# Chunk 2 of the second MLP's input product in seven half-width products, with its output pieces moved into the next pair

### Which function is being tuned?

```python
x = bucket_attention(q, k, v, proj)          # 2 x 8 heads, 768 positions, 64 wide -> 1536 tokens x 512
h = x @ w_in0                                # 512 -> 2048
g = (a0 + a1*h + a2*h**2 + a3*h**3) / (1 + abs(b0)*abs(h) + abs(b1)*h**2 + 1e-6)
x = g @ w_out0                               # 2048 -> 512
h = x @ w_in1                                # the second MLP: 512 -> 2048
g = h * clip(h + 3, 0, 6) / 6
out = g @ w_out1                             # 2048 -> 512
```

### What does the change do?

From the second pair on, the two plain products of chunk 2 become seven products of half chunks (256 columns, two 128-row steps), by the same scheme as chunks 0 and 1. The sums of chunk 2's inputs (`t2`) are made once, by GpSimd and ScalarE, during pairs 0 and 1. The four half accumulators share the two banks of the plain products; VectorE clears one half of each pair's first bank ahead of the next pair. The chunk 2 pieces of a pair move behind the seven full-width products of the next pair; pieces of chunk 0 are put between the half products. ScalarE splits the output weights later in the pair. Gates 4 and 5 use the buffers of gates 0 and 1. Cut to its core:

```diff
-        gate = t_abs + t_den + t_num
+        gate = t_abs + t_den + t_abs
@@ GpSimd
-            for p in range(BLOCKS):
+            lower_back(0)
+            pool.wait_ge(y_free, 4 + CHUNKS * KT)
+            combine2(t2_block(0), hi2(0, 1), hi2(0, 0), ALU.subtract, 0)
+            combine2(t2_block(0), t2_block(0), lo2(0, 1), ALU.add, 1)
+            combine2(t2_block(0), t2_block(0), lo2(0, 0), ALU.subtract, 2)
+            combine2(t2_block(1), hi2(1, 1), t2_block(0), ALU.subtract, 3)
+            combine2(t2_block(1), t2_block(1), lo2(1, 1), ALU.add, 4)
+            sum_weights(1)
+            lower_pair(1)
+            lower_t2(0)
+            pool.wait_ge(t2_lo_made, 1)
+            combine2(t2_block(2), t2_block(1), hi2(0, 0), ALU.subtract, 5)
+            combine2(t2_block(2), t2_block(2), lo2(0, 0), ALU.subtract, 6)
+            lower_t2(1)
+            pool.wait_ge(t2_lo_made, 2)
+            combine2(t2_block(3), hi2(1, 0), t2_block(1), ALU.subtract, 7)
+            combine2(t2_block(3), t2_block(3), lo2(1, 0), ALU.add, 8)
+            for p in range(1, BLOCKS):
                 lower_back(p)
                 if p + 1 < BLOCKS:
                     sum_weights(p + 1)
+                    if p == 1:
+                        lower_t2(2)
+                        lower_t2(3)
                     lower_pair(p + 1)
@@ ScalarE, rest_of_block
                 copy(acc_c[:, :], acc_b[:, :], p, SIX)
+                upper_back(p)
...
                 upper_u(p, 3)
+                if p >= 1:
+                    if p == 1:
+                        upper_t2(2)
+                        upper_t2(3)
+                    if p + 1 < BLOCKS:
+                        upper_pair(p + 1, 0, 1)
+                    copy(half_b, half_a, p, ONE2)
+                    copy(s5[:, 0:PART], half_c, p, FIVE2)
+                    if p + 1 < BLOCKS:
+                        upper_pair(p + 1, 2)
+                    act.wait_ge(copied, copies(p, 5))
+                    copy(half_c, half_b, p, SIX2)
                 relu(p, 4)
                 upper_u(p, 4)
                 relu(p, 5)
                 upper_u(p, 5)
-                if p + 1 < BLOCKS:
-                    upper_pair(p + 1)
+                if p == 0:
+                    upper_pair(1, 0, 1, 2)
+                    upper_t2(0)
+                    upper_t2(1)
@@ VectorE
+            def zero(p):
+                if p + 1 < BLOCKS:
+                    dve.wait_ge(gate_made, GATES * p + 5)
+                    nc.vector.memset(half_a, 0.0).then_inc(zeroed, 1)
@@ block_of_pair
-                if p >= 1:
-                    add_pieces(p - 1, 10, 11)
...
                 gates(p, 2)
+                if p >= 1:
+                    add_pieces(p - 1, 8)
                 lower_u(p, 1)
                 gates(p, 3)
+                if p >= 1:
+                    add_pieces(p - 1, 9)
                 lower_u(p, 2)
                 lower_u(p, 3)
...
+                if p >= 1:
+                    add_pieces(p - 1, 10, 11)
+                    add_pieces(p, 0, 1, 2)
+                    combine(half_d, SEVEN2, half_c, p, 5)
+                    add_pieces(p, 3)
+                    combine(half_b, THREE2, half_b, p, 5)
+                    gates(p, 4)
+                    zero(p)
+                    add_pieces(p, 4)
+                    gates(p, 5)
+                    lower_u(p, 4)
+                    add_pieces(p, 5)
+                    lower_u(p, 5)
+                    add_pieces(p, 6, 7)
@@ TensorE
+            def later_chunk2(p):
+                pieces(p - 1, 2, 0, 1, 2, 3)
+                pe.wait_ge(zeroed, p)
+                product(p, half_a, 0, *half(0, 0), start=False)
+                pieces(p, 0, 0)
+                if p == 1:
+                    pe.wait_ge(t2_lo_made, 4)
+                product(p, half_c, 4, *sum2(0))
+                pieces(p, 0, 1)
+                pe.wait_ge(copied, copies(p, 4))
+                product(p, half_b, 5, *sum2(1), start=False)
+                pieces(p, 0, 2)
+                pe.wait_ge(copied, copies(p, 6))
+                product(p, half_a, 1, *half(1, 0), start=False)
+                product(p, half_c, 6, *sum2(2), start=False)
+                pieces(p, 0, 3)
+                product(p, half_b, 7, *half(1, 1), start=False)
+                pe.wait_ge(summed, sums(p, 3))
+                product(p, half_c, 3, *sum2(3), start=False)
                 pieces(p, 1, 0, 1, 2, 3)
-                pieces(p, 2, 0, 1)
...
-            for p in range(BLOCKS):
-                if p >= 1:
-                    product_one(p)
-                    product_five(p)
-                    pieces(p - 1, 2, 2, 3)
+            block_of_pair(0)
+            first_chunk2()
+            for p in range(1, BLOCKS):
+                product_one(p)
+                product_five(p)
                 block_of_pair(p)
-            pieces(BLOCKS - 1, 2, 2, 3)
+                later_chunk2(p)
+            pieces(BLOCKS - 1, 2, 0, 1, 2, 3)
```

More of the change, by code:

```diff
@@ L144, in bucket_attention_and_two_mlps @@
         t_den = [sb(f"t_den{j}", [P, CHUNK]) for j in range(2)]
-        t_num = [sb(f"t_num{j}", [P, CHUNK]) for j in range(2)]
+        numer = ExitStack()
+        with numer:
+            t_num = [sb(f"t_num{j}", [P, CHUNK], F32, numer) for j in range(2)]
+            numer.pop_all().close()
+        t2_third = sb("t2_third", [P, 2, 2, P * 2], F32R)
         g_hi = [sb(f"g_hi{j}", [P, CHUNK], F32R) for j in range(2)]
@@ L181, in bucket_attention_and_two_mlps @@
         PIECES = 4 * CHUNKS
-        PRODUCTS = 9
-        ONE, FIVE, SIX, TWO, SEVEN, THREE, FOUR, PLAIN1, PLAIN2 = range(1, PRODUCTS + 1)
+        PART = CHUNK // 2
+        ONE, FIVE, SIX, TWO, SEVEN, THREE, FOUR, PLAIN1, PLAIN2 = range(1, 10)
+        ONE2, FIVE2, SIX2, TWO2, SEVEN2, THREE2, FOUR2 = range(8, 15)
         PARTS = 5
@@ L186, in bucket_attention_and_two_mlps @@
         plain = (r_ps[1], y_ps[3])
+        half_a, half_b = plain[0][:, 0:PART], plain[0][:, PART:CHUNK]
+        half_c, half_d = plain[1][:, 0:PART], plain[1][:, PART:CHUNK]
         gate_src = (acc_a, c22, acc_b, acc_c, plain[0], plain[1])
@@ L258, in bucket_attention_and_two_mlps @@
         u_lo_made = sem("u_lo_made")
+        t2_summed = sem("t2_summed")
+        t2_hi_made = sem("t2_hi_made")
+        t2_lo_made = sem("t2_lo_made")
+        zeroed = sem("zeroed")
         piece_done = sem("piece_done")
@@ L303, in t_block, with x_half, t2_block, t2 @@
             return t_sum[:, k % 2, :, :]
+        def x_half(x, k, half):
+            at = CHUNK * 2 + PART * half
+            return x[:, 2 * k:2 * k + 2, at:at + PART]
+        def t2_block(k):
+            return t_sum[:, k % 2, 1, :].rearrange("p (k n) -> p k n", k=2)
+        def t2(k, s):
+            if k == 2:
+                return t2_third[:, s, :, :]
+            at = (CHUNK, CHUNK + PART, None, CHUNK * 2 + PART)[k]
+            return (x_hi, x_lo)[s][:, 0:2, at:at + PART]
+        def prod(p, some):
+            return 14 * p - 5 * (p >= 1) + some
+        def copies(p, some):
+            return 6 * p - 3 * (p >= 1) + some
+        def sums(p, some):
+            return 4 * p - 2 * (p >= 1) + some
         def output_complete(engine, passes, d):
@@ L566, in _, with combine2, lower_t2, hi2 @@
             lower_pair(0)
-            for p in range(BLOCKS):
+            def combine2(dst, x, y, op, count):
+                pool.wait_ge(t2_summed, count)
+                nc.gpsimd.tensor_tensor(dst, x, y, op).then_inc(t2_summed, 1)
+            def lower_t2(k):
+                pool.wait_ge(t2_hi_made, k + 1)
+                nc.gpsimd.tensor_tensor(t2(k, 1), t2_block(k), t2(k, 0).bitcast(F32), ALU.subtract)\
+                    .then_inc(t2_lo_made, 1)
+            def hi2(k, half):
+                return x_half(x_hi, k, half).bitcast(F32)
+            def lo2(k, half):
+                return x_half(x_lo, k, half).bitcast(F32)
+            lower_back(0)
[16 more added lines that the diff above has]
+            for p in range(1, BLOCKS):
                 lower_back(p)
@@ L705, in upper_t, with upper_pair @@
                 nc.scalar.activation(t_hi[:, k, :, :], t_block(k), ACT.Copy).then_inc(t_hi_made, 1)
-            def upper_pair(p):
+            def upper_pair(p, *some):
                 to = w_two[p % 2]
@@ L711, in upper_pair @@
                     act.wait_ge(y_done, 2 * FT + 7)
-                for j, src in enumerate((w_raw[0][:, :], w_raw[1][:, :], w_sum[:, :, :].rearrange("p s n -> p (s n)"))):
+                for j in some:
+                    src = (w_raw[0][:, :], w_raw[1][:, :], w_sum[:, :, :].rearrange("p s n -> p (s n)"))[j]
                     part = slice(2 * j, 2 * j + (2 if j < 2 else 4))
@@ L719, in upper_pair, with upper_t2 @@
                         .then_inc(w2_hi_made, 1)
+            def upper_t2(k):
+                act.wait_ge(t2_summed, (3, 5, 7, 9)[k])
```

(87 more changed lines are left out.)

### What did one profiled run look like?

The page is one execution under the profiler, slowest core; times in us unless marked ns, Lnnn a source line. Parts: engine busy times, 40 slices in busy tenths (PEclk is TensorE's granted clock), DMA queues, the critical chain, the costliest instruction groups (busy, mean ns, idle before and its releaser), DMA issues.

```text
span 735.8 us, 10717 instructions
## 1 busy us (share of the span) xinstructions
PE 728.1 (99%) x3676; PEld 575.1 (78%) x3676; DVE 549.0 (75%) x997; ACT 463.7 (63%) x821; POOL 248.2 (34%) x229
## 2 busy tenths in 40 slices
PE   8999999999999999999999999999999999999997
PEld 4676777767777888888888888888888888888886
DVE  7887887878777888899888988965637556374654
ACT  6877787878767888776667777863514425153350
POOL 3444455445423544000000079433424223343210
PEclk9999999999999999999999999999999999999999
DMA  7455645533101332000000000101110101110004
GB/s 196 111 148 145 163 114 132 140 103 86 56 0 58 89 113 86 1 0 0 0 0 0 1 0 1 29 29 29 33 53 30 30 29 30 53 34 29 29 1 171
DMA packets 35007, 43.28 MB, mean 59 GB/s; under 512 B 4160, under 2 KB 23312, under 8 KB 34960
## 3 DMA queue, kind: packets, MB, share of 16 engines
q1 hardware_dynamic: 34640, 42.15, 21.0%
q10 hardware_dynamic: 320, 0.53, 0.3%
HBM read 26.61 MB, written 3.15 MB: 40 GB/s over the span
## 4 chain that ended last, share of the span: by engine, by line
PE 96%; DVE 1%; ACT 1%; DMA 1%; issue 0%; SPq 0%
PE y_ps L1244 18%; PE t_ps L1137 9%; PE o_ps L1155 8%; PE h_ps L1171 6%; PE h_ps L1172 6%; PE y_ps L1276 6%; PE y_ps L1275 6%; PE h_ps L1173 6%; PE y_ps L1277 6%; PE s_ps L1127 4%; PE s_ps L1123 4%; PE r_ps L1256 2%; PE r_ps L1255 2%; PE r_ps L1257 2%; PE h_ps L1256 2%; PE h_ps L1255 2%
## 5 line engine op out<-in xcount | busy, mean ns | idle before, releaser
L1244 PE MATMUL y_ps<-g_hi,slot 128*128 128x512 f32 x384 | 126.3, 390 | 0.0
L477 POOL TENSOR_SCALAR probs<-probs,row_inv 128x768 f32<-128x768 f32 x96 | 86.6, 906 | 107.2 <-DVE row_inv L871 107.2
L1018 DVE TENSOR_TENSOR y_sum<-y_ps,y_sum 128x512 f32<-128x512 f32 x84 | 58.1, 691 | 63.0 <-PE y_ps L1277 63.0
L593 ACT ACTIVATE probs<-probs,least 128x768 f32<-128x768 f32 x96 | 89.9, 937 | 17.8 <-DVE probs L866 17.1
L866 DVE TENSOR_SCALAR_CACHE_REDUCE probs<-s_ps 128x768 f32<-128x768 f32 x96 | 91.7, 955 | 3.7 <-PE s_ps L1127 1.8
L1244 PEld LDWEIGHTS y_ps<-g_hi,slot 128*128 128x128 f32 x384 | 72.0, 188 | 15.9 <-DVE g_lo L978 0.7
L1137 PE MATMUL t_ps<-ident,probs 128*128 128x128 f32 x576 | 82.6, 278 | 0.5 <-DVE pt_first L881 0.4
L1171 PE MATMUL h_ps<-x_hi,slot 128*128 (+1 forms) x192 | 75.1, 391 | 0.0
L1137 PEld LDWEIGHTS t_ps<-ident,probs 128*128 128x128 f32 x576 | 63.5, 140 | 14.5 <-issue 9.2
L1172 PE MATMUL h_ps<-x_lo,slot 128*128 (+1 forms) x192 | 74.7, 389 | 0.0
L1173 PE MATMUL h_ps<-x_hi,slot 128*128 (+1 forms) x192 | 74.7, 389 | 0.0
(11 more groups left out here) (158 smaller groups left out, 1740.8 us busy)
## 6 DMA issues: line engine op xcount, KB each, us to landing
w_raw<-in_moe_w_in SPq DMA_DIRECT2D x32, 256.0 KB, 2.7
w_raw<-in_moe_w_out SPq DMA_DIRECT2D x32, 256.0 KB, 2.8
raw<-in_q SPq DMA_DIRECT2D x16, 192.0 KB, 3.2
v_nat<-in_v SPq DMA_DIRECT2D x16, 192.0 KB, 3.2
raw<-in_k SPq DMA_DIRECT2D x15, 192.0 KB, 3.4
k_main<-q_main SPq DMA_DIRECT2D x15, 192.0 KB, 2.6
k_cross<-q_main SPq DMA_DIRECT2D x15, 192.0 KB, 3.0
k_cross<-q_cross SPq DMA_DIRECT2D x15, 192.0 KB, 3.5
```

The source lines that it names most:

```text
L593: nc.scalar.activation(probs[r][:, :], probs[r][:, :], ACT.Exp, scale=-1.0, bias=least[:, r:r + 1], accum_out=row_sum[:, r:r + 1]).then_in ...
L1244: last = mm(y_ps[d][:, :], still, moving, start=(f == 0 and a == 0), stop=(f == FT - 1 and a == 2))
```

### How fast was the old version?

| what | value |
|---|---|
| time, median of 3 runs (lowest to highest) | 737.69 us (737.69 to 739.04) |
| the profiled execution: its own time, its span | 737.48 us, 735.8 us |
| granted TensorE clock, mean | 0.999 |
| PE busy | 728.1 us, 99% |
| PEld busy | 575.1 us, 78% |
| DVE busy | 549.0 us, 75% |
| ACT busy | 463.7 us, 63% |
| POOL busy | 248.2 us, 34% |
| chain that ended last, by engine | PE 96%; DVE 1%; ACT 1%; DMA 1% |

### What did the forecast say?

The prediction took the matrix engine to bound the second MLP, by columns streamed: 737.7 - 2.8 (narrower products) + 0.9 (two waits) = 735.8 us, range 734.4 to 738.4 us.

### Did it help?

New time over old: 1.005, so close to no change.

The changed kernel takes 742.51 us (median of 6 runs, 739.76 to 743.49) against 737.91 us before on the same chips: ratio 1.005, interval 1.0035 to 1.0065. It is 4.6 us slower. The profiled execution took 743.49 us, the slowest of the six, with a span of 741.6 us.

A forecast was written before the change was run, and what follows sets the result against it.

The forecast's parts named there:

- two single waits: Second MLP: two new waits expected once each, about 0.5 us in pair 1 and about 0.4 us at the end.
- The matrix engine bounds the stage, columns streamed decide: Second MLP: matrix engine rows run without idle time, 96% of the span, so columns streamed decide unless a wait opens.
- 0.40 us saved per pair: Seven later pairs: 5.44 us of plain products replaced by 42 half-width matmuls at 5.04 us; 2.8 us saved over seven pairs.
- Zeroing, half copies, half sums and the reordered output pieces go to engines with room: Second MLP: this added or moved work goes to engines with room; output pieces, 1.36 us each, cover the half chain's copies.
- GpSimd priced by its own duration only: Pair 1, chunk 2's sums: one GpSimd subtraction priced at 1.27 us, two in 2.54, queued behind the weight sums.
- A wait of 0.5 us in pair 1 for the last low part of the sums: Pair 1: the second half product waits about 0.5 us for GpSimd's two last low parts of chunk 2's sums.
- A wait of 0.4 us at the end: Last gate: four pieces ahead, 5.44 us, against a chain of about 5.5 us with additions between; about 0.4 us.
- The strongest way to the other side: Every pair: copy after the first product and half chain leave 0.6 us, 4.2 us over seven pairs, giving 739.1 us.

### Why was the prediction wrong?

The forecast was 735.8 us (737.7 less 2.8 for the narrower products, plus 0.9 for two single waits); 742.5 us were measured, against 737.9 us before. The main cause: in most pairs the first output piece waits for gate 3's low part on VectorE. It is late because two output additions were put into VectorE's chain ahead of it and because GpSimd's subtractions run beside it, which took that low part from 0.68 to 1.81 us in pair 4. Together with the sums of chunk 2, which add 1.97 us to pair 0 and a wait to pair 1, this costs more than the products save: in the trace some 4.4 us in the five middle pairs (2 to 6) and 3.4 us in pairs 0 and 1, against 2.05 us saved. Making the next weights' high parts later took the waits out of all the middle pairs and brought the second MLP from 261.5 to 257.1 us (255.8 us before); between the medians the loss fell from 4.6 to 2.4 us. With the sums cut to a few columns as well the second MLP fell to 253.7 us, and the kernel took 736.75 us against 738.27 us before.

- **The matrix engine bounds the stage, columns streamed decide: right, as long as nothing waits.** With all waits gone the second MLP was 2.05 us shorter than before.
- **0.40 us saved per pair: right in kind, 0.30 us measured** (31.28 to 30.98 us). The half products take 0.71 to 0.72 us for six matmuls, as priced, but the output pieces between them take 1.38 to 1.40 us instead of 1.36 us. Seven pairs give 2.1 us, not 2.8 us.
- **"Zeroing, half copies, half sums and the reordered output pieces go to engines with room": this step failed.** VectorE was busy 75% of the span before and 76% after, so it has room on average. But its chain from the seventh product to gate 3's low part had 0.92 us of slack in pair 4, and two additions with a short wait take 1.4 us (616.11 to 616.72 and 618.45 to 619.05, and 0.23 us of waiting ahead of the first). The piece itself is due 0.71 us later than before, behind a half product, so about 0.2 us were left. The change also has ScalarE make the next weights' high parts earlier, so that GpSimd's subtraction began at 619.79 and no longer at 624.56 us; it made gate 3's low part 1.13 us longer, and the piece came 0.98 us late. With the two additions cut to 8 columns, pairs 2 to 6 ran without a wait although the low parts still took up to 1.2 us.
- **GpSimd priced by its own duration only: what it adds to VectorE's instructions was put at nothing.** The forecast took 1.27 us per subtraction and asked when GpSimd is done. It did not ask what VectorE does meanwhile. Five such operations added to the kernel before, with no reader, cost 1.30 us of the second MLP. The trace of the kernel before shows it already: a low part of 1.23 us beside a weight sum, its neighbours at 0.68 us. The Trainium skill, "SBUF — State Buffer", section "Who interferes with whom", says that a VectorE instruction with two SBUF inputs contends with a GpSimd instruction that reads SBUF, and that one with at most one SBUF input, outside the two-port modes, does not. The traces agree: 0.68 to 1.81 us for the low part, whose two inputs lie in SBUF, and 0.67 us beside GpSimd for the gate's product, which reads PSUM.
- **A wait of 0.5 us in pair 1 for the last low part of the sums: right in its place**, 0.73 us long; another 0.32 us were lost at that pair's first piece.
- **A wait of 0.4 us at the end: wrong, there is none.** The last pair is 0.30 us shorter, like the undisturbed ones; its last low part ended at 731.86 us, and the piece that needs it started at 732.20 us. (The forecast's own figures, a chain of 5.5 us against pieces of 5.44 us, leave 0.06 us; the rest of the 0.4 us was put on additions in between without a price.)
- **The strongest way to the other side, a few tenths of a microsecond in every pair, 739.1 us: a loss in many pairs, but in another place and larger.** That sum, 737.7 - 2.8 + 4.2, left out the two single waits, and its result lay above the stated range, which ended at 738.4 us. The loss was put on the copies of the partial results; no wait stands there in any trace. The waits stand at the first output piece, about 1.0 us beyond an undisturbed pair in four of the five middle pairs of one trace and in three of them in another.

### What carries over to other kernels?

When work is moved between other operations of an engine, find the transfer of results that the bounding engine waits for next, and count the slack of that one chain; the engine's busy share says nothing of it. Before GpSimd is given more work, or the same work earlier, look which VectorE instructions with both inputs in SBUF will run beside it, and price them at their contended length in the trace of before. A part of a change that costs more than it saves can be found with a cheap run: narrow its operations to a few columns and leave the order and the semaphores.

### What did the hardware show that was not expected?

- The contention goes by which instruction starts first. In the second MLP of the changed kernel 22 of VectorE's 48 low parts started while a GpSimd operation ran, and each of them ended 0.55 us after the end of that operation; the other 26 took 0.68 to 0.69 us. In pair 4 a GpSimd subtraction of 1.29 us started at 619.79, gate 3's low part at 619.82, and the low part took 1.81 us. In pair 3, which hardly waited, gate 3's low part (the second of the two in the first line) started 0.52 us behind the weight sum of the second line and took 1.22 us (timelines of VectorE and GpSimd, kernel after):

```profile
587.46 2.12 DVE L1112 SCALAR_TENSOR_TENSOR u_lo<-t_den,u_hi 128x512 fp32r<-128x512 f32 x2
587.84 1.19 POOL L559 TENSOR_TENSOR w_sum<-w_sum,w_raw 128x256 f32<-128x256 f32 x1
```

Where the low part started first, GpSimd paid: with the two additions cut to 8 columns, a low part at 617.03 kept its 0.68 us, and a weight sum that started 0.05 us behind it took 1.23 us instead of 0.74 us.
- So a small shift decides whether a pair stalls. In two executions of the same changed kernel the stalled middle pairs were 2, 4, 5, 6 and 2, 5, 6. In all seven, gate 3's low part started 0.02 to 0.03 us behind a subtraction and took 1.80 to 1.81 us; in the three others it started 0.39 to 0.52 us behind a weight sum and took 1.22 to 1.23 us. What shifts these starts is not shown; that they also make the spread of 3.7 us between the kernel's first six runs is inferred.
- An output piece of 512 columns that stands between products of 256 columns takes 1.38 to 1.40 us, against 1.36 us in a row of its own kind. The extra 0.02 to 0.04 us is spread over five of its six matmuls (0.228 to 0.236 us from start to start, instead of 0.227 us); why is open.
